# The scale and offset ahead of the split, products of c times G three units ahead, and an earlier copy of expert layer one

**Trace summary.** One profiled execution on the slowest core, in us unless ns is written; L12 is line 12 of the kernel. 1 busy time (PEld: TensorE's weight loads), 2 busy tenths in 40 slices (PEclk: granted clock), 3 DMA queues, 4 the chain that ended last, 5 costly groups with the idle time before them and its releaser, 6 DMA issues.

```text
span 738.6 us, 11129 instructions
## 1 busy us (share of the span) xinstructions
PE 686.6 (93%) x3931; PEld 552.3 (75%) x3931; DVE 465.3 (63%) x692; ACT 335.3 (45%) x580; POOL 138.6 (19%) x147
## 2 busy tenths in 40 slices
PE   4479999999999599789999999999999999999998
PEld 2468988888985243568888888888888888888886
DVE  5789897995756464976645545446464454644644
ACT  1236766767751224445434443443444344434442
POOL 1575775761221000920000000000000000000000
PEclk8569999999999879899999999999999999999999
DMA  7887879764667992000100101001010010100101
GB/s 202 209 210 210 219 217 223 189 230 207 234 223 283 429 425 116 1 0 1 58 0 1 58 0 58 0 0 57 0 57 0 0 57 0 50 8 0 58 1 57
DMA packets 31366, 80.28 MB, mean 109 GB/s; under 512 B 6496, under 2 KB 14688, under 8 KB 28512
## 3 DMA queue, kind: packets, MB, share of 16 engines
q1 hardware_dynamic: 31328, 79.76, 33.5%
HBM read 70.32 MB, written 9.44 MB: 108 GB/s over the span
## 4 chain that ended last, share of the span: by engine, by line
PE 75%; DVE 14%; DMA 4%; issue 4%; POOL 2%; ACT 1%; DVEq 0%; ACTq 0%
PE bank L1263 17%; PE bank L1265 17%; PE bank L1264 17%; PE bank L1129 5%; PE bank L1248 4%; DVE kp L761 4%; DMA kvbuf<-in_v_dram 3%; PE bank L1112 2%; PE bank L1199 2%; DVE ex L820 2%; PE bank L1093 2%; PE bank L1219 1%; DVE mx L808 1%; DVE cT L935 1%; PE bank L1039 1%
## 5 line engine op out<-in xcount | busy, mean ns | idle before, releaser
L1263 PE MATMUL bank<-w_hi,r_hi 128*128 128x512 f32 x576 | 227.3, 395 | 6.5 <-DVE r_lo L982 6.5
L1264 PE MATMUL bank<-w_lo,r_hi 128*128 128x512 f32 x576 | 226.0, 392 | 0.0
L1265 PE MATMUL bank<-w_hi,r_lo 128*128 128x512 f32 x576 | 225.9, 392 | 0.0
L979 DVE TENSOR_TENSOR win_sb<-win_sb 128x512 f32<-128x512 f32 x144 | 105.1, 730 | 175.0 <-ACT win_sb L736 173.9
L736 ACT ACTIVATE win_sb<-bank 128x512 f32<-128x512 f32 x144 | 86.1, 598 | 236.7 <-PE bank L1248 236.7
L1263 PEld LDWEIGHTS bank<-w_hi,r_hi 128*128 128x128 f32 x576 | 109.0, 189 | 32.2 <-DVE r_lo L982 9.3
L1265 PEld LDWEIGHTS bank<-w_hi,r_lo 128*128 128x128 f32 x576 | 109.3, 190 | 23.0
L1264 PEld LDWEIGHTS bank<-w_lo,r_hi 128*128 128x128 f32 x576 | 109.3, 190 | 23.0 <-issue 0.2
L982 DVE TENSOR_TENSOR r_lo<-win_sb,r_hi 128x512 fp32r<-128x512 f32 x144 | 104.2, 724 | 15.0
L745 ACT ACTIVATE r_hi<-win_sb 128x512 fp32r<-128x512 f32 x144 | 91.0, 632 | 13.1
L1129 PE MATMUL bank<-vx,aT 72*128 72x96 f32 (+1 forms) x640 | 70.6, 274 | 5.0 <-issue 4.3
(11 more groups left out here) (134 smaller groups left out, 583.3 us busy)
## 6 DMA issues: line engine op xcount, KB each, us to landing
late<-in_moe_w_dram SPq DMA_DIRECT2D x8, 2048.0 KB, 16.3
kvbuf<-in_k_dram SPq DMA_DIRECT2D x16, 576.0 KB
kvbuf<-in_v_dram SPq DMA_DIRECT2D x16, 576.0 KB
out_dram<-win_sb SPq DMA_DIRECT2D x36, 256.0 KB, 2.1
qbuf<-in_q_dram SPq DMA_DIRECT2D x8, 1024.0 KB, 10.9
early<-in_moe_w_dram SPq DMA_DIRECT2D x4, 2048.0 KB, 11.8
early_third<-in_moe_w_dram SPq DMA_DIRECT2D x2, 2048.0 KB, 11.7
win_sb<-in_moe_w_in_dram SPq DMA_DIRECT2D x4, 1024.0 KB, 5.8
```

Of the source, the lines that this page charges most:

```text
L979: dve.tensor_tensor(sq_sb[:, f % 2, :], r_sb[:, f % 2, :], r_sb[:, f % 2, :], ALU.mult).then_inc(sq_ready, 1)
L1263: pe.matmul(acc, r2_hi[:, f % 2, toks], w_hi[:, f, :], start=(f == 0), stop=False)
L1264: pe.matmul(acc, r2_hi[:, f % 2, toks], w_lo[:, f, :], start=False, stop=False)
L1265: last = pe.matmul(acc, r2_lo[:, f % 2, toks], w_hi[:, f, :], start=False, stop=(f == F2C - 1))
```

**Starting point.**

| what | value |
|---|---|
| time, median of 3 | 739.06 us (737.74 to 741.77) |
| span of the profiled execution | 738.6 us |
| PE busy | 686.6 us (93%) |
| DVE, ACT, GpSimd busy | 465.3, 335.3, 138.6 us |
| first piece after layer one in the chain of waits (PE L1189) | starts at 247.99 us |
| DVE L979, mean of 144; the one at 306.47 us | 730 ns; 1.78 us |
| last DVE operation of the chain (L968) | starts at 735.29 us |

**Task.**

```python
h = np.maximum(slot_input[e] @ w1[e], 0.0)      # 8 experts, 4 slots each; w1 512x1024
slot_out[e] = h @ w2[e]                         # w2 1024x512
x = c @ slot_out                                # 4608x32 @ 32x512
h = x @ w_in                                    # 512 x 2048
r = np.maximum(h, 0.0)
g = s * (r * r) + b                             # s, b: one number each
return (g @ w_out).astype(np.float32)           # 2048 x 512
```

**Patch.** s and b move from the finished output tiles to the squared relu: DVE computes s r r (gate), ACT adds b and rounds (high), DVE subtracts (low). The GpSimd sum of w_out, its product with ones, and the bias row go away. The output tiles are copied by DVE and ACT in turn. The product c times G of a unit is issued three units ahead (before: two). The h copies of layer one come ahead of the copies of turned combine weights on ACT, with two turns ahead of the fold in place of four; the ten others stand among the experts of layer two. The tokens' order in cT follows the tiles, so that its copies are contiguous, and the loads of q and the stores follow that order. The sums, h, slot_out and G are stored by column chunk, so that the weight loads read contiguous columns.

```diff
@@ -70,6 +70,7 @@
     MAT = DC * F1
     EARLY = 3
     WO = 2
+    AHEAD = 3
...
@@ -175,13 +175,13 @@
         last_slot = sb("last_slot", [P, MAT])
 
         slot_sum = group_sum[:, 0, :]
+        slot_cols = group_sum[:, 1, :]
         c4 = group_sum[:, 2:4, :].rearrange("p a f -> p (a f)")[:, 0:2 * QT * P].rearrange(
             "p (n j a s) -> p n j a s", n=2, j=QT, a=QUADS)
         h_sb = group_sum[:, 0:2, :].rearrange("p a f -> p (a f)")
         so_sb = group_sum[:, 2, :]
         soT = group_sum[:, 3, 0:DC * SLOTS].rearrange("p (c r) -> p c r", c=DC)
         g_part = [group_sum[:, 0, :], group_sum[:, 1, :], group_sum[:, 2, :], pn[:, :]]
-        w_sum = win_sb[:, 3, 0:D]
...
@@ -221,6 +221,14 @@
 
 
         TILE_ORDER = (2, 3, 0, 1)
+
+        def tile_rows(t):
+            i, j = t // TPP, t % TPP
+            first = 2 * i * S
+            if j == 2 * QT:
+                return out[first + QT * P:first + (QT + 1) * P, :]
+            first += (j // QT) * (QT * P + P) + j % QT
+            return out[first:first + QT * (P - 1) + 1:QT, :]
...
@@ -396,32 +402,28 @@
 
 
         TURNS = 3 * PAIRS
-        EARLY_TURNS = TURNS - EXPERTS
+        FIRST_TURNS = (0, 1)
+        TURNS_W2 = ((2, 3), (4,), (5, 6), (7,), (8, 9), (10,), (11,), ())
 
         def turn_tiles(n):
             first = TPP * (n // 3) + QT * (n % 3)
             return slice(first, first + (QT, QT, 1)[n % 3])
 
         def turned(n, rows):
-
-            i, w = n // 3, n % 3
-            if w < 2:
-                first = (2 * i + w) * S
-                return cT[rows, first:first + QT * P].rearrange("c (p j) -> c j p", j=QT)
-            return cT[rows, 2 * i * S:2 * (i + 1) * S].rearrange("c (b s) -> c b s", b=2)[:, :, QT * P:S]
+            return cT[rows, P * turn_tiles(n).start:P * turn_tiles(n).stop]
 
         def turn_bank(n, rows):
-
-            if n % 3 < 2:
-                return bank[n % 2][rows, 0:QT * P].rearrange("c (j p) -> c j p", j=QT)
-            return bank[n % 2][rows, 0:P].rearrange("c (b s) -> c b s", b=2)
+            return bank[n % 2][rows, 0:P * (turn_tiles(n).stop - turn_tiles(n).start)]
 
         def g_block(n, rows):
 
             half = F2 // WO
             i, part = n * BANK // half, n * BANK % half
             c = F2C // WO
-            return g_st[rows, half * i:half * (i + 1)].rearrange("r (c p) -> r p c", c=c)[:, part // c:(part + BANK) // c, :]
+            return g_st[rows, half * i:half * (i + 1)].rearrange("r (c p) -> r c p", c=c)[:, :, part // c:(part + BANK) // c]
+
+        def g_found(n, rows):
+            return bank[G_B[n % 2]][rows, :].rearrange("r (p c) -> r c p", c=F2C // WO)
 
...
@@ -531,14 +535,10 @@
                 sp.dma_start(early[:, i, :].rearrange("p (c f) -> p c f", f=D),
                              w_out[i * half:(i + 1) * half, :].rearrange("(p c) f -> p c f", p=P)).then_inc(wout_in[i], 16)
 
-            def store(c, order):
-                for n, m in enumerate(order):
-                    sp.wait_ge(o_ready, c * MT + (n + 1))
-                    sp.dma_start(out[bass.ds(c * CH + m * P, P), :], o_sb[:, m, :]).then_inc(stored[m], 16)
-
-            with sp.Fori(0, CHUNKS - 1) as c:
-                store(c, TILE_ORDER)
-            store(CHUNKS - 1, range(MT))
+            for c in range(CHUNKS):
+                for n, m in enumerate(TILE_ORDER):
+                    sp.wait_ge((o_dve, o_act)[n % 2], 2 * c + n // 2 + 1)
+                    sp.dma_start(tile_rows(MT * c + m), o_sb[:, m, :]).then_inc(stored[m], 16)
...
@@ -587,20 +587,6 @@
             pool.memset(sT[:, :, :, :], 0.0).then_inc(sT_zero, 1)
             pool.wait_ge(ps_ready, GROUPS)
             pool.memset(hT[:, :, :, :], 0.0).then_inc(hT_zero, 1)
-
-            pool.wait_ge(g_part_psum, F2 // BANK)
-            for i in range(WO):
-                pool.wait_ge(wout_in[i], 16)
-                wv = early[:, i, :].rearrange("p (c f) -> p c f", f=D)
-                for c in range(F2C // WO):
-                    n = i * (F2C // WO) + c
-                    if n == 0:
-                        continue
-                    if n == 1:
-                        pool.tensor_tensor(w_sum, wv[:, 0, :], wv[:, 1, :], ALU.add).then_inc(wsum_step, 1)
-                    else:
-                        pool.wait_ge(wsum_step, n - 1)
-                        pool.tensor_tensor(w_sum, w_sum, wv[:, c, :], ALU.add).then_inc(wsum_step, 1)
...
@@ -689,18 +675,20 @@
             act.activation(c_sb[:, :, :], c_sb[:, :, :], ACT.Exp).then_inc(c_exp, 1)
 
             for n in range(TURNS):
-                if n == EARLY_TURNS:
+                if n == 0:
 
                     act.wait_ge(matrix_used, EXPERTS)
                     act.wait_ge(comb, 6)
+                    rows = BANK // F1C
                     for half in range(2):
-                        act.activation(h_sb[:, BANK * half:BANK * (half + 1)], bank[2 + half][:, :], ACT.Copy,
+                        act.activation(h_sb.rearrange("p (c q) -> p c q", c=F1C)[:, :, rows * half:rows * (half + 1)],
+                                       bank[2 + half][:, :].rearrange("p (q c) -> p c q", c=F1C), ACT.Copy,
                                        scale=den_over).then_inc(h_kept, 1)
                 act.wait_ge(cT_psum, n + 1)
-                act.activation(turned(n, slice(0, P)), turn_bank(n, slice(0, P)),
-                               ACT.Copy).then_inc(cT_hi, 1)
+                act.activation(turned(n, slice(0, P)), turn_bank(n, slice(0, P)), ACT.Copy).then_inc(cT_hi, 1)
             act.wait_ge(matrix_used, 2 * EXPERTS)
-            act.activation(so_sb, bank[4][:, :], ACT.Copy).then_inc(so_kept, 1)
+            act.activation(so_sb.rearrange("p (c q) -> p c q", c=DC), bank[4][:, :].rearrange("p (q c) -> p c q", c=DC),
+                           ACT.Copy).then_inc(so_kept, 1)
             act.wait_ge(soT_psum, 1)
             act.activation(soT, bank[5][:, 0:DC * SLOTS].rearrange("p (c r) -> p c r", c=DC), ACT.Copy).then_inc(soT_kept, 1)
...
@@ -716,39 +704,61 @@
 
             def keep_g(n):
                 act.wait_ge(g_psum, n + 1)
-                act.activation(g_block(n, slice(0, P)), bank[G_B[n % 2]][:, :].rearrange("r (p c) -> r p c", c=F2C // WO),
-                               ACT.Copy).then_inc(g_hi, 1)
+                act.activation(g_block(n, slice(0, P)), g_found(n, slice(0, P)), ACT.Copy).then_inc(g_hi, 1)
+
+            def relu(n, u, before):
+
+                act.wait_ge(h_ready, u + 1)
+                if before:
+                    act.wait_ge(g_ready, u - 1)
+                act.activation(r_sb[:, n % 2, :], bank[4 + n % 2][:, :], ACT.Relu).then_inc(r_ready, 1)
+
+            def high(n, u, c, first):
+
+                act.wait_ge(g_ready, u + 1)
+                if n >= 2:
+                    act.wait_ge(unit_done, c * (F2C - 1) + (n - 1))
+                elif not first:
+                    act.wait_ge((unit_done, acc_ready)[n], c * (F2C - 1, MT)[n])
+                act.activation(r2_hi[:, n % 2, :], g_sb[:, n % 2, :], ACT.Identity, bias=sb_col[:, 1:2]).then_inc(hi_ready, 1)
+
+            def finish(c, odd, second, m):
+
+                act.wait_ge(acc_ready, c * MT + (m + 1))
+                if not second:
+                    act.wait_ge(stored[m], c * 16)
+                act.activation(o_sb[:, m, :], acc_bank(odd, m)[:, :], ACT.Copy).then_inc(o_act, 1)
+
+            def units(c, odd, first, second, final):
+
+                for f in range(F2C):
+                    if not (final and f == F2C - 1):
+                        relu(f + 1, c * F2C + (f + 1), not first or f)
+                    high(f, c * F2C + f, c, first)
+                    if first and f + 1 < F2C:
+                        split(f + 1)
+                    if first and f < 2:
+                        keep_g(2 + f)
+                    if not first and f in (0, 2):
+                        finish(c - 1, not odd, second, TILE_ORDER[1 + f])
 
             keep_part(0)
             keep_part(1)
             keep_g(0)
             keep_g(1)
+            keep_part(2)
+            keep_part(3)
+            act.wait_ge(sb_ready, 32)
+            relu(0, 0, False)
             split(0)
-            keep_part(2)
-            def units(c, first):
-
-                for f in range(F2C):
-                    if first and f:
-                        split(f)
-                    act.wait_ge(h_ready, c * F2C + (f + 1))
-                    if not (first and f < 2):
-                        act.wait_ge(lo_ready, c * F2C + (f - 1))
-                    act.activation(r_sb[:, f % 2, :], bank[4 + f % 2][:, :], ACT.Relu).then_inc(r_ready, 1)
-                    if first and f == 0:
-                        keep_part(3)
-
-                    if f >= 2:
-                        act.wait_ge(unit_done, c * (F2C - 1) + (f - 1))
-                    elif not first:
-                        act.wait_ge((unit_done, acc_ready)[f], c * (F2C - 1, MT)[f])
```

(154 more changed lines are left out.)

7 lines of the change are left out of this document (1 added, 6 removed).

**Forecast.** TensorE was taken as busy from about 325 us, so only what stands ahead and the tail could move: 739 - 9 - 1.5 - 7.5 + 1 = 722 us, range 715 to 729; faster 0.95.

**After the run.** Faster: a run takes 2.8% less time than it did.

| | before | changed |
|---|---|---|
| time, median | 739.97 us (737.74 to 741.77, 4 runs) | 719.78 us (718.14 to 722.03, 4 runs) |
| ratio to before | | 0.9722, 95% interval 0.9689 to 0.9754 |
| span of the profiled execution | 738.6 us | 720.2 us |
| PE, DVE, ACT, GpSimd busy | 686.6, 465.3, 335.3, 138.6 us | 674.5, 435.7, 335.8, 114.6 us |

The account below looks back on a forecast made before the run.

Parts of the forecast that it names:

- The first chunk: Chunk 0 of the last stage: 12.5 us lost, 5 us left without GpSimd's sum of w_out, so 7.5 us saved.
- Layer two: Expert layer two: h copies straight after layer one, then weights limit; it ends near 274.5 us, 9 us saved.
- the turns keep up: Expert layer two: with unstrided copies, turns of the combine weights keep pace with weights; last w2 matrix lands near 272 us.
- Contiguous weight loads: Contiguous weight loads and copies between layer two and the first product: about 1.5 us saved.
- The tail: End of the kernel: last tiles are copied in another order, about 1 us more.
- The way to a slower kernel: Last stage: relu, gate, high, low handovers stretch 144 units by 0.2 us, costing 29 us, 751 us; slower given 0.03.
- The steady part: From about 325 us: TensorE busy in every stretch, 354 matmuls in 80 us, nearly all left in place by the change.
- The milder rival: Layer two: earlier-issued w_out shares the queue with last w2 matrices, layer two ends where it did; 731 us, no chance given.

**Why the prediction was right, and where its terms were not.**

I had forecast 722 us (715 to 729) and the time was 719.78 us. The mechanisms were the right ones, but that the sum came out within 2 us is in part luck. I had put 9 us on layer two, 1.5 us on the way to the first product, 7.5 us on the last stage and 1 us against it on the tail; the spans show 6.2, 2.3, 11.8 and 1.9 us.

**The main cause: GpSimd's sum of w_out was holding VectorE.** Without that sum alone the kernel before took 729.99 us for 740.88, 11.5 us of its stretches behind layer one; with the sum alone put back the changed kernel took 732.22 us for 719.78, 9.4 us of those stretches. While GpSimd added rows, most of VectorE's operations with two SBUF inputs took 1.6 to 1.8 us for 0.69, and the one that reads PSUM took 1.10 to 1.12 us beside it and 1.09 without it. In the first chunk VectorE has three such operations a unit, 5 us against 2.94 us of products, so TensorE waited.

**The first chunk: right mechanism, too small.** I gave this 7.5 us, leaving 5 us of loss for the first units and a reduced clock. The stage shrank by 11.8 us, to 423.98 us against 423 us of bare products: nearly nothing is lost. The reduced clock of the first 25 us (0.77 granted from 310 to 325) was itself a result of the waits for VectorE: with the sum alone taken out it is 1.00 from 298 on, and in the changed kernel from 295 on. The sum accounts for 9.6 us of the 11.8 by taking it out, and for 7.9 by putting it back; the other 2.1 us come from the rest of the change to this stage, which no run separates further. The sum also cost 1.9 us ahead of the first product.

**Layer two: right mechanism, too large.** I expected 9 us from the earlier h copies, with the weights as the next limit, at 274.5 us. It ended at 277.5 us, 6.2 us nearer to layer one. Two steps failed. The first is worth 1.7 us: I had the last w2 matrix land at 272 us, from the queue's mean rate. By the mean rate it was nearly moved by then, but a load is whole only with the last of the 16 DMA engines' parts. In the changed kernel 14 parts landed by 273.1 us and the last at 274.25, and sixteen products of 1.92 us stand behind it, which gives 276.2 us for my 274.5. The second is worth the other 1.3 us: I wrote that the turns keep up with unstrided copies. They do later, but TensorE waits 1.8 us for VectorE's part of the second pair, and its clock is at 0.50 behind the wait: 3.64 us for products that take 1.92. With the turns moved one expert later that loss went, and layer two still ended 29.5 us behind layer one (29.6 in the changed kernel), on the weights and on the half clock behind the wait for them. With that wait filled with products whose result nothing uses, it ended 28.35 us behind, the first product followed in 11.85 us for 13.5, and the kernel took 716.04 us against 720.44 for the changed one, 1.3 us of it from a shorter tail.

**What the parts of layer two are worth.** With the order of turns and h copies alone put back, layer two ended 4.3 us later; with the strided copies alone, 5.1 us. They overlap: undoing either gives up most of the 6.2 us. Of both, 1.65 us came back in the next stretch, which ran at full clock in those runs and not in the changed kernel.

**Contiguous weight loads: 1.5 us expected, 2.3 us measured in the stretch to the first product, but for another reason.** 1.9 us of that stretch's old length was GpSimd again, which leaves 0.4 us for the loads and copies. Reading every eighth column does cost 334 ns a load against 191. But with the strided loads put back alone, layer two ended 0.8 us later and the first product followed 0.7 us sooner: the fold behind layer two took 1.0 us more, and the clock stayed full where the changed kernel has 3.06 us at half clock for products that take 1.92. The kernel before was at half clock there too (3.51 us).

**The tail: 1 us expected, 1.9 us measured.** The last bank to end (tile 3) was copied ahead of tile 1, whose store waits for both. In the order in which the banks end the tail took 3.95 us for 5.25.

**The way to a slower kernel was real, and the change avoids it.** I had named a chain of relu, gate, high and low that stretches each unit by 0.2 us, to 751 us. With the product only two units ahead and the four operations in a row, each unit took 0.24 us more and the kernel 753.20 us. The third unit ahead, with the order of operations that it allows, is what makes the longer chain free. The steady part gained nothing, as TensorE was busy throughout before and after (354 and 355 matmuls in 80 us).

**The milder rival fell.** I had feared that the earlier loads of w_out delay the last w2 matrices, so that layer two ends where it did and the time is 731 us. It ended 6.2 us sooner, and with the turns one expert later, holding the loads of w_out back until the last matrix had come changed that matrix's arrival by 0.1 us (26.15 us behind layer one for 26.06).

**What to carry to other kernels.**

Before crediting an off-path engine with free work, look at what the other engines' operations cost while it runs: a sum on the otherwise idle GpSimd cost 9.4 to 11.5 us by stretching most of VectorE's two-SBUF-input operations to 1.6 to 1.8 us from 0.69. When a chain grows longer than the unit that hides it, pay with one more unit of lookahead, not with time. When a load's arrival is worked out from a queue's mean rate, add the time until its slowest engine is done: the mean rate put the last matrix 2.2 us too early here. And when a wait for data can't be shortened, see what the clock does behind it: moving the wait to the last expert won nothing, and filling it there with unused products won 2.8 us. No run filled a wait without that move.

**What the runs showed of the hardware that I had not expected.**

- A stride of four fp32 values in an SBUF output costs ScalarE 1.12 to 1.14 us for 0.60 (128x512) and VectorE 1.09 to 1.10 for 0.69 (32x512, where one input has the same stride). A weight load that reads every eighth value takes 334 ns for 191, at full clock. A strided PSUM input costs nothing to see: G's copies, strided on the PSUM side after the change and on the SBUF side before it, went from 1.07 to 0.60 us. The Trainium skill ("SBUF — State Buffer", "Door 1: The DMA port swizzle", the note on SBUF cachelines) says that each access that crosses to a new 16-byte line pays a penalty, and a stride of four fp32 values meets a new line each time; there the trace agrees. The same note counts four fp32 values as a stride for free, and there the times above speak against it.
- The 16 parts of a 2 MB load landed 2.0 to 2.6 us apart, first to last. With nothing queued behind the last w2 matrix, 14 landed by 24.77 us behind layer one and the other two at 26.07 and 26.15, and the first product on it started 0.04 us behind the last. The lag was there with and without more loads queued behind. What makes one or two engines lag no run shows.
- Kernels with nearly the same work up to the end of layer one reached it between 243.5 and 252.6 us in their profiled executions: more than most of the effects studied here, while in three profiled executions of the changed kernel the stretches behind it repeated to 0.1 us.
